# Attention, routing and experts on one core: routing tables into PSUM, v pooling of three batches onto GpSimd, and 14 TensorE products without a reader

## The diff under test

VectorE pools v of batch 0 only; batches 1 to 3 are pooled by GpSimd in three pairwise additions per pair of heads, placed between its first 12 weight chunks. GpSimd scatters rows in groups of three or two between further chunks, and SyncE waits for each turn's rows by a semaphore of its own. The small tables of the picks and of the block lists (`tmp`, `logit`, `rev`, `region0`, `e8`, `at_end` and others) lie in PSUM instead of SBUF. The 1e-9 and the factor 8 of the normalisation are put into an additional row of `v_pool` and into its ones column, so `normalise` has one operation fewer per tile. The first three turns pick one step later, ahead of that step's pooling and normalisation. For the last tile the gates are made ahead of its rows. Block 0 waits for the rows of turn 0 alone. During the last picks TensorE does 14 products of 128x512 into a bank that nobody reads, in five groups, each started by one step of the picks.

```diff
-EARLY_TURNS = 2
-EARLY_SENT = 2 * TURN_FROM[EARLY_TURNS]
-MID_SENT = 2 * TURNS[EARLY_TURNS]
+FIRST_SENT = 2 * TURNS[0]
+EARLY_SENT = 2 * TURNS[1]
+MID_SENT = 2 * TURNS[2]
+LATE_SENT = 2 * TURNS[3]
...
+        one = TURN_MAX * EXPERTS
+        ranks, tmp, noisy, logit = (ps[:, G_BANK, n * one:(n + 1) * one].rearrange("p (t e) -> p t e", e=EXPERTS)
+                                    for n in range(4))
+        is_pick = ps[:, G_BANK, 0:2 * TILES * EXPERTS].rearrange("p (t k e) -> p t k e", k=2, e=EXPERTS)
+        row_if = ps[0:1, G_BANK, 0:table].rearrange("p (b e) -> p b e", e=EXPERTS)
+        rev = ps[:, G_BANK, table:table + one].rearrange("p (t e) -> p t e", e=EXPERTS)
+        e8 = ps[:, G_BANK, table + one:table + one + 8 * EXPERTS].rearrange("p (j e) -> p j e", e=EXPERTS)
+        region0 = ps[:, G_BANK, table + one + 64:table + one + 72]
+        totals = ps[:, G_BANK, table + one + 72:table + one + 80]
+        next_top = ps[:, G_BANK, table + one + 80:table + one + 80 + TURN_MAX]
+        at_end = ps[0:1, AT_BANK + 1, 0:table].rearrange("p (b e) -> p b e", e=EXPERTS)
...
+            sp.wait_ge(x_sent_first, 16 * FIRST_SENT)
+            sp.sem_inc(first_landed, 1)
+            for n in range(CHUNKS + RING, CHUNKS + RING + 3):
+                load_w(n)
             sp.wait_ge(x_sent_early, 16 * EARLY_SENT)
             sp.sem_inc(early_landed, 1)
-            for n in range(CHUNKS + RING, CHUNKS + RING + 2):
+            for n in range(CHUNKS + RING + 3, CHUNKS + RING + 7):
                 load_w(n)
             sp.wait_ge(x_sent_mid, 16 * MID_SENT)
             sp.sem_inc(mid_landed, 1)
-            for n in range(CHUNKS + RING + 2, CHUNKS + RING + 4):
+            for n in range(CHUNKS + RING + 7, CHUNKS + RING + 9):
                 load_w(n)
-            sp.wait_ge(x_sent_late, 16 * (2 * TILES - EARLY_SENT - MID_SENT))
+            sp.wait_ge(x_sent_late, 16 * LATE_SENT)
+            sp.sem_inc(first_landed, 1)
             sp.sem_inc(early_landed, 1)
             sp.sem_inc(mid_landed, 1)
-            for n in range(CHUNKS + RING + 4, 2 * CHUNKS):
+            for n in range(CHUNKS + RING + 9, 2 * CHUNKS):
...
+            def pool_v(u):
+
+                pool.wait_ge(v_in[u % VRING], 16 * (u // VRING + 1))
+                done = 2 * (u - PAIRS)
+                raw = v_raw[:, u % VRING, :].rearrange("p (k c) -> p k c", c=2)
+                pool.tensor_tensor(v_two[:, :], raw[:, :, 0], raw[:, :, 1], ALU.add).then_inc(v_paired, 1)
+                pool.wait_ge(v_paired, done + 1)
+                two = v_two[:, :].rearrange("p (k c) -> p k c", c=2)
+                pool.tensor_tensor(v_four[:, :], two[:, :, 0], two[:, :, 1], ALU.add).then_inc(v_paired, 1)
+                pool.wait_ge(v_paired, done + 2)
+                pool.wait_ge(v_summed, PAIRS)
+                pool.wait_ge(v_mapped, 2 * (u // PAIRS - 1) + u % PAIRS // 2 + 1)
+                four = v_four[:, :].rearrange("p (k c) -> p k c", c=2)
+                pool.tensor_tensor(v_sum[:, u % PAIRS, :], four[:, :, 0], four[:, :, 1], ALU.add).then_inc(v_summed, 1)
...
             for n in range(SPLIT_FIRST):
                 split_chunk(n)
-            n = SPLIT_FIRST
-            for turn in range(EARLY_TURNS):
-                rows = rows_of(turn)
-                for at in range(0, len(rows), 2):
-                    send_rows(turn, rows[at:at + 2])
-                    if n < CHUNKS:
-                        split_chunk(n)
-                        n += 1
-            rows = rows_of(EARLY_TURNS)
-            send_rows(EARLY_TURNS, rows[0:4])
-            pool.wait_ge(slots_ready, len(TURNS))
-            pool.wait_ge(x_sent_early, 16 * EARLY_SENT)
-            for turn, rows in ((EARLY_TURNS, rows[4:]), (EARLY_TURNS + 1, rows_of(EARLY_TURNS + 1))):
-                for at in range(0, len(rows), 2):
-                    split_next(1, n - CHUNKS, second_chunk(n - CHUNKS), 2 * STAGE)
+                for u in POOL_V.get(n, ()):
+                    pool_v(u)
+            rows = rows_of(0)
+            for n in range(SPLIT_FIRST, CHUNKS):
+                at = (n - SPLIT_FIRST) * 3
+                send_rows(0, rows[at:at + 3])
+                split_chunk(n)
+            rows = rows_of(1)
+            n = 0
+            for at in range(0, len(rows), 3):
+                send_rows(1, rows[at:at + 3])
+                if at + 3 < len(rows):
+                    pool.wait_ge(x_sent_first, 16 * FIRST_SENT)
+                    split_next(1, n, second_chunk(n), 2 * STAGE)
                     n += 1
-                    send_rows(turn, rows[at:at + 2])
+            rows = rows_of(2)
+            for at in range(0, len(rows), 2):
+                send_rows(2, rows[at:at + 2])
+                pool.wait_ge(x_sent_early, 16 * EARLY_SENT)
+                split_next(1, n, second_chunk(n), 2 * STAGE)
+                n += 1
+            rows = rows_of(3)
+            for at in range(0, len(rows), 2):
+                send_rows(3, rows[at:at + 2])
+                if at:
+                    pool.wait_ge(x_sent_mid, 16 * MID_SENT)
+                split_next(1, n, second_chunk(n), 2 * STAGE)
+                n += 1
...
+                if t == TILES - 1:
+                    pe.wait_ge(split, 1)
...
+            for mark, count in BUSY_AT:
+                pe.wait_ge(routed, mark)
+                for _ in range(count):
+                    pe.matmul(ps[:, V_BANK, :], w_split[:, 0:P], w_split[:, 0:BANK], start=True, stop=True)
             rank(len(TURNS) - 1)
...
-            act.wait_ge(first_known, 2)
-            load_early(0, early_landed)
+            act.wait_ge(first_known, 1)
+            load_early(0, first_landed)
             exp_gap(len(TURNS) - 1)
             copy_rows(0)
             relu(0)
             copy_h(0)
             act.wait_ge(lists_ready, 1)
+            act.wait_ge(first_known, 2)
...
                 dve.wait_ge(attended, t + 1)
-                dve.tensor_scalar(sums[:, 0, :].rearrange("p (a b) -> p a b", a=2), mixed[:, :, :, HCOLS], 1e-9, float(POOL),
-                                  ALU.add, ALU.mult).then_inc(summed, 1)
-                dve.wait_ge(summed, t * 2 + 1)
-                dve.reciprocal(sums[:, 1, :], sums[:, 0, :]).then_inc(summed, 1)
-                dve.wait_ge(summed, t * 2 + 2)
-                dve.tensor_tensor(x_rows[:, t, :].rearrange("p (a b d) -> p a b d", a=2, d=HD), mixed[:, :, :, 0:HD],
-                                  sums[:, 1, :].rearrange("p (a b) -> p a b", a=2).unsqueeze(3)
-                                  .to_broadcast([P, 2, HEADS // 2, HD]), ALU.mult)
+                dve.reciprocal(shares[:, :].rearrange("p (a b) -> p a b", a=2), mixed[:, :, :, HCOLS]).then_inc(summed, 1)
+                dve.wait_ge(summed, t + 1)
                 r = max(q for q in range(len(TURNS)) if TURN_FROM[q] <= t)
-                dve.tensor_tensor(gate_prod[:, t - TURN_FROM[r], :, :].rearrange("p e (a b) -> p a b e", a=2),
-                                  mixed[:, :, :, HD:HCOLS], sums[:, 1, :].rearrange("p (a b) -> p a b", a=2).unsqueeze(3)
-                                  .to_broadcast([P, 2, HEADS // 2, 2 * EXPERTS]), ALU.mult).then_inc(rows_made, 1)
+
+                def by_column(n):
+                    return shares[:, :].rearrange("p (a b) -> p a b", a=2).unsqueeze(3).to_broadcast([P, 2, HEADS // 2, n])
+
+                def make_rows():
+                    return dve.tensor_tensor(x_rows[:, t, :].rearrange("p (a b d) -> p a b d", a=2, d=HD),
+                                             mixed[:, :, :, 0:HD], by_column(HD), ALU.mult)
+
+                def make_gates():
+                    return dve.tensor_tensor(gate_prod[:, t - TURN_FROM[r], :, :].rearrange("p e (a b) -> p a b e", a=2),
+                                             mixed[:, :, :, HD:HCOLS], by_column(2 * EXPERTS), ALU.mult)
+
+                if t < TILES - 1:
+                    make_rows()
+                    make_gates().then_inc(rows_made, 1)
+                else:
+                    make_gates().then_inc(last_gates_made, 1)
+                    dve.wait_ge(last_gates_made, 1)
+                    dve.wait_ge(rows_made, TILES - 1)
+                    dve.tensor_reduce(gates_sb[:, 0:TURNS[r], :], gate_prod[:, 0:TURNS[r], :, :],
+                                      axis=AX.X, op=ALU.add).then_inc(gated, 1)
+                    make_rows().then_inc(rows_made, 1)
...
-                    if PLACE_AT.index(step) == EARLY_TURNS - 1:
-                        need_rows(0)
-                        need_rows(1)
+                    need_rows(PLACE_AT.index(step))
+                if step in FIRST_AT:
+                    if step == FIRST_AT[0]:
+                        dve.wait_ge(consts_in, 16)
+                        dve.wait_ge(consts_made, MADE)
+                        link(dve.tensor_copy(rev, rev_sb[:, :, :]))
+                        link(dve.tensor_copy(region0, region0_sb[:, :]))
```

(89 more changed lines are left out.)

62 lines of the change are left out of this document (32 added, 30 removed).

## The computation

```python
# attention: 4 batches, 8 heads, 576 positions, 64 columns per head
k_p = k.reshape(B, H, 72, 8, 64).mean(axis=3); v_p = v.reshape(B, H, 72, 8, 64).mean(axis=3)
attn = exp(scale * q @ k_p.T - max); attn = attn / (sum(attn) + 1e-09)
x = (attn @ v_p)                                   # 2304 x 512
# experts: w1 8 x 512 x 1024, w2 8 x 1024 x 512
noisy_logits = x @ w_gate + log1p(exp(x @ w_noise)) * noise     # 2304 x 8
top2 = the two largest of each token; top2_w = softmax over these two
out[token] += top2_w * (relu(x @ w1[e]) @ w2[e])   # for both e of top2
# dense network: w_in 512 x 2048, w_out 2048 x 512
h = out @ w_in; y = maximum(0.01 * h, h) @ w_out
```

## The kernel as it stood

| | |
|---|---|
| time, median of 3 runs | 1077.89 us (1076.13 to 1080.1) |
| the profiled execution's own time | 1074.86 us |
| its span in the profile | 1072.8 us |
| busy: TensorE / VectorE / ScalarE / GpSimd | 1035.0 / 378.0 / 272.8 / 380.1 us |
| chain that ended last | PE 90%, DVE 7%, issue 2%, ACT 1% |
| mean granted TensorE clock | 0.981 of full |

### Its profile

The page is one execution under the profiler, slowest core; times in us unless marked ns, Lnnn a source line. Parts: engine busy times, 40 slices in busy tenths (PEclk is TensorE's granted clock), DMA queues, the critical chain, the costliest instruction groups (busy, mean ns, idle before and its releaser), DMA issues.

```text
span 1072.8 us, 16321 instructions
## 1 busy us (share of the span) xinstructions
PE 1035.0 (96%) x5208; PEld 872.7 (81%) x5209; DVE 378.0 (35%) x679; ACT 272.8 (25%) x498; POOL 380.1 (35%) x414
## 2 busy tenths in 40 slices
PE   5988699999999999999999999999999999999998
PEld 5887578888888888888888887888888888888887
DVE  6987734222212212122121223643324333333222
ACT  4443112222222222222222221332222222222222
POOL 3338782552809164371908308801101100000000
PEclk9988689999999999999999999999999999999999
DMA  8944462341515233241514315311101101001001
GB/s 312 344 161 165 175 194 89 109 136 60 182 42 161 83 117 120 86 156 51 174 59 147 98 49 159 117 48 40 29 12 59 40 20 60 20 1 40 1 1 39
DMA packets 53926, 106.05 MB, mean 99 GB/s; under 512 B 7424, under 2 KB 7552, under 8 KB 53888
## 3 DMA queue, kind: packets, MB, share of 16 engines
q1 hardware_dynamic: 35456, 63.59, 18.5%
q10 hardware_dynamic: 12672, 23.07, 6.4%
q0 software_dynamic: 5760, 18.88, 5.2%
HBM read 77.47 MB, written 28.05 MB: 98 GB/s over the span
## 4 chain that ended last, share of the span: by engine, by line
PE 90%; DVE 7%; issue 2%; ACT 1%; DMA 0%; SPq 0%; DVEq 0%; ACTq 0%
PE ps L665 27%; PE ps L667 26%; PE ps L666 26%; PE ps L691 3%; PE ps L672 2%; PE ps L601 1%; PE ps L623 1%; DVE maxima L1040 1%; PE ps L779 1%; DVE v_sum L1034 1%; DVE k_sum L1026 1%; PE ps L611 1%; DVE x_rows L1058 0%; DMA k_raw<-in_kT_dram 0%; PE ps L588 0%
## 5 line engine op out<-in xcount | busy, mean ns | idle before, releaser
L502 POOL TENSOR_TENSOR w_split<-w_raw,w_split 128x512 fp32r<-128x512 f32 x144 | 186.7, 1297 | 12.0
L500 POOL TENSOR_SCALAR w_split<-w_raw 128x512 fp32r<-128x512 f32 x144 | 91.3, 634 | 214.7 <-PE ps L667 210.9
L665 PE MATMUL ps<-w_split,hT_hi 128*128 (+1 forms) x344 | 139.6, 406 | 2.7 <-DVE hT_lo L1198 2.7
L665 PE MATMUL ps<-w_split,xs_hi 128*128 (+1 forms) x344 | 138.4, 402 | 2.3 <-DVE xs_lo L1191 2.3
L667 PE MATMUL ps<-w_split,hT_lo 128*128 (+1 forms) x344 | 135.6, 394 | 0.0
L666 PE MATMUL ps<-w_split,hT_hi 128*128 (+1 forms) x344 | 135.0, 392 | 0.0
L666 PE MATMUL ps<-w_split,xs_hi 128*128 (+1 forms) x344 | 134.8, 392 | 0.0
L667 PE MATMUL ps<-w_split,xs_lo 128*128 (+1 forms) x344 | 134.7, 392 | 0.0
L548 POOL DMA_INDIRECT y_in<-y_blocks,y_rows x36 | 34.8, 966 | 254.3 <-DVE x L1326 201.2
L665 PE MATMUL ps<-x_hi,w_split 128*128 128x512 f32 (+1 forms) x320 | 119.4, 373 | 0.6 <-DVE x_lo L1359 0.6
L1371 DVE TENSOR_TENSOR g_sb<-h_small,ps 128x512 f32<-128x512 f32 (+1 forms) x80 | 50.7, 634 | 192.8 <-ACT h_small L1008 191.1
(11 more groups left out here) (165 smaller groups left out, 1512.5 us busy)
## 6 DMA issues: line engine op xcount, KB each, us to landing
w_raw<-in_wall_dram SPq DMA_DIRECT2D x160, 256.0 KB
xs<-x_sorted ACTq DMA_DIRECT2D x45, 256.0 KB
y_blocks<-y_sb ACTq DMA_DIRECT2D x43, 256.0 KB, 2.0
k_raw<-in_kT_dram SPq DMA_DIRECT2D x16, 288.0 KB, 5.2
q_sb<-in_qT_dram SPq DMA_DIRECT2D x18, 256.0 KB, 4.3
v_raw<-in_vT_dram SPq DMA_DIRECT2D x16, 288.0 KB, 4.7
out_dram<-h_sb SPq DMA_DIRECT2D x10, 256.0 KB, 2.0
x_sorted<-zero_rows SPq DMA_DIRECT2D x9, 256.0 KB, 4.2
```

The source lines that it names most:

```text
L500: pool.tensor_scalar(hi, w_raw[:, a, :], 1.0, 0.0, ALU.mult, ALU.add).then_inc(split_hi, 1)
L502: pool.tensor_tensor(lo, w_raw[:, a, :], hi.bitcast(F32), ALU.subtract).then_inc(split, 1)
L665: pe.matmul(out_ap, lhs_hi, rhs_hi, start=first, stop=False)
```

## A guess before measuring

The change acts in the first 140 us, with TensorE soon the limit and its later products unchanged; 7 + 6 + 1 = 14 us off 1077.9 gives 1064 us, between 1056 and 1073 us in 8 of 10 cases.

## On the chip

Run time stayed within half a per cent, down by 0.35%.

The changed kernel takes 1071.68 us (median of 14 runs, 1069.82 to 1075.44), the kernel before, on the same chips, 1075.83 us (14 runs, 1072.25 to 1082.33). The ratio is 0.9965, with a 95% interval of 0.9951 to 0.9979: about 4 us faster, where 14 us had been forecast. The profiled execution took 1069.9 us, its span is 1068.2 us, 4.6 us under that of before.

A forecast was written before the change was run, and what follows sets the result against it.

The forecast's parts named there:

- time won ahead of the experts reaches the end nearly whole: From 140 us on, the chain is TensorE's unchanged products, so time won ahead should reach the end nearly whole.
- attention 7: Between 36 and 102 us, VectorE's relief shrinks the stretch by 7 us, since TensorE soon becomes the limit.
- clock 6: From 100 to 138 us, busier TensorE and 14 products keep the clock up: 6 us of at most 10.
- lists 1: List tables in PSUM lose most of the excess of one 1.52 us VectorE operation beside GpSimd: 1 us.
- 18 us of pooling against 30 idle microseconds: GpSimd takes on some 18 us of pooling, which its 30 idle microseconds between 36 and 102 us can hold.
- The prediction's own contrary case: Pooling delays GpSimd's splits and scatters, three batches 2 us each; blocks 3 and 4 wait: about 1084 us; slower given 0.04.
- 8.2 us off VectorE: Twelve v sums of 742 ns leave VectorE, 11 of them between 36 and 102 us: 8.2 us.

## Afterwards

### Why the prediction was wrong

**The main cause.** The prediction said that time won ahead of the experts reaches the end nearly whole, since TensorE's products behind are the same. That step failed. The change brings TensorE to block 2 of the experts 10.5 us earlier, but block 3 needs rows of all four turns, and the last scatter on GpSimd ended at 143.48 us instead of 144.07. TensorE waited 3.9 us and then worked at half clock for some products; 4.7 us of lead were left at block 4 and 4.6 at the end. With two splits moved ahead of the last two scatters the wait grew to 9.0 us and the kernel was 5.9 us slower than the changed one (ratio to before 1.002); with three fewer splits in front of the last scatter the wait was gone and it was 6.2 us faster (0.9907). Neither touches anything that TensorE does before block 3. From `up` of block 0 until TensorE transposes block 4's rows the kernel before needs 45.9 us, the changed one 46.9, and these two 52.8 and 41.3: the better clock and the wait cancel in the changed kernel. Without the wait the kernel is 10 us faster than before and not 14, so the three terms of the sum (attention 7, clock 6, lists 1) were together some 4 us too large as well. From block 4 on every profile needs the same 904.7 to 904.8 us: a lead that is still there at block 4 does reach the end whole. What the prediction left out is the first blocks of the experts.

**What GpSimd can hold.** The prediction set 18 us of pooling against 30 idle microseconds between 36 and 102 us and found room. The pooling took 17 us (12 times 0.67, 0.43 and 0.31 us), and the room was there, up to 70 us. But 25.4 of these 30.6 idle microseconds lay ahead of the first scatter; from there to the end of the last, GpSimd was busy for 61.1 of 75.1 us before and 60.4 of 72.5 us after, most of the rest being gaps of 0.15 to 0.3 us ahead of each scatter. The sum asked whether GpSimd's work fits, and not when its last scatter ends. The first one started 2.0 us later than before. The prediction's own contrary case, blocks 3 and 4 waiting for their rows, named this place, but priced it as a delay of GpSimd (1084 us), where an unmoved GpSimd is enough to cap a gain.

**Attention, forecast 7 us.** The last `attend` ended 5.7 us earlier. Close to the forecast, but in part by luck. The prediction took 8.2 us off VectorE between 36 and 102 us, with 11 of the 12 v sums in that stretch. Three of the twelve stand ahead of it, one at 26.65 and two from 30.61 us on, so the stretch has nine, 6.7 us, and VectorE's busy time there fell by 5.1 us. The nine in the kernel before:

```profile
L1034 DVE TENSOR_REDUCE v_sum<-v_raw x9: 741/742/743, 35.3 to 84.6; 128x72 f32<-128x576 f32 x9
```

And the end of attention moves from one execution to the next. In the profiles of the five kernels whose edits act only behind it (GpSimd's last 14 scatters, or the 14 products), the last `attend` ended at 105.2, 106.4, 107.9, 108.5 and 110.3 us, between 6.0 and 1.0 us ahead of the kernel before, of which there is one profile. With v pooled on VectorE again, `attend` ended only 0.7 us later in the profiled execution, at a better clock, while the kernel was 5.6 us slower, by way of GpSimd's later scatters. How much of the 5.7 us is VectorE's relief and how much the clock that an execution happens to get between 60 and 105 us is open.

**The clock, forecast 6 us, and the lists, forecast 1 us.** Together 10.5 less 5.7, that is 4.8 us by block 2 instead of 7. The granted clock between 100 and 138 us rose from 0.62 to 0.87, and taking the 14 products out delayed block 2 by 4.6 us. At the end this is worth nothing measurable (1072.15 us without the products, 1071.68 with them), because block 3 waits in one case and not in the other. With the last fourteen scatters one after the other block 3 does not wait either, and there too the kernels with and without the products are only 0.5 us apart (1072.67 and 1073.16), with ScalarE held up in both profiles; with fewer splits between the scatters, the fastest order, it was not run. So no run shows the products' worth at the end. The lists got shorter by more than the 1 us of the forecast, though not all of it by PSUM. In the timeline of the changed kernel the operation that took 1.52 us takes 0.52, and so do its neighbours:

```profile
119.42 0.52 DVE L1315 TENSOR_TENSOR probsT<-bnum,ps 1x360 f32<-1x360 f32 x1
...
119.97 0.52 DVE L1316 TENSOR_TENSOR probsT<-probsT,ps 1x360 f32<-1x360 f32 x1
```

These two were 0.82 and 1.52 us before, when splits ran beside them; here only scatters did. From the first to the last list operation VectorE needed 7.7 us instead of 11.0. Of these 3.3 us, 1.05 is a conversion that was not moved to PSUM: it took 1.23 us beside a split before and 0.18 us now, with no split beside it. So how much PSUM brought and how much GpSimd's other order is open. `down` of block 0 follows its `up` after 8.3 us instead of 11.6; 1.8 of that is `up` itself at the better clock, and without the 14 products it is 10.5 us.

**The last picks did not get shorter.** From the last `attend` to `up` of block 0 it is 11.0 us before and 11.1 after. TensorE's ranking and turning there gained 1.0 us from the full clock, and one operation of the picks gave it back. It is in the timeline of all engines:

```profile
111.68 1.29 POOL L549 TENSOR_TENSOR w_split<-w_raw,w_split 128x512 fp32r<-128x512 f32 x1
111.77 1.24 DVE L1201 TENSOR_TENSOR picked<-picks 128x24 f32<-128x24 f32 x1
...
117.41 1.29 POOL L549 TENSOR_TENSOR w_split<-w_raw,w_split 128x512 fp32r<-128x512 f32 x1
...
117.72 0.22 DVE L1305 TENSOR_TENSOR probs<-tri,ps 128x64 f32<-128x64 f32 x1
```

`picked` has two inputs in SBUF, both parts of the tile `picks`, which was not moved to PSUM; it took 1.24 us and ended within 0.05 us of GpSimd's split, which had started before it. Before, the same shape took 0.18 us, with only scatters on GpSimd, and it took 0.18 us after too in the kernel with v on VectorE, where no split stood beside it. The last row, with one input in PSUM, ran in the middle of such a split and took 0.22, as its counterpart before did without one (0.23). The Trainium skill, page "SBUF — State Buffer", section "Who interferes with whom", states that a VectorE instruction with two SBUF inputs contends with a GpSimd instruction that reads SBUF, that the ports which the two share are an exclusive lock, and that the order of issue decides who blocks. The trace agrees, with 1.24 us against 0.18. The change runs splits beside the last picks, which the kernel before did not, so part of what the tables in PSUM save there is a cost that the change itself brings; no run puts the tables back in SBUF to measure it.

### What to carry to other kernels

When a serial stage is shortened, list every stream that the next stage waits for, and ask of each when its last item comes, not whether its engine has idle time. Here the lead on TensorE was worth only what the last of 36 scatters on GpSimd allowed, and moving three 2 us weight splits, with the loads of their chunks, behind that scatter was worth more (6.2 us) than the whole change (4 us). A part that shows no effect when taken out, such as the 14 products, may be hidden behind the other stream: it was worth 4.6 us at block 2 and nothing at the end. And where executions differ ahead of the place that an edit touches, compare the stretch behind that place: one pair of profiles put the kernel with fewer splits 3.3 us ahead, while the stretch from `up` of block 0 to block 4 gave 5.6 us, near the 6.2 us of the medians.

### What the runs showed of the hardware that was not expected

ScalarE stood still for 8.7 us, with TensorE idle for 6.9 us behind it, in a kernel that sent its last fourteen indirect DMAs without a split between them, and for 1.5 us in a second kernel of that order; the profile names no engine as the one that ended the wait, and the cause is open. With a split after every second pair the one profile does not show it, and the kernel took 0.9907 instead of 0.997 of the time before. The granted clock between 80 and 105 us was 0.80 in one profile and 1.00 in another, with TensorE busy for 21.6 and 21.3 of the 25 us (159 and 192 instructions), and 10 to 14 runs of one kernel lay 5 to 9 us apart; the kernel with fewer splits between the scatters had the narrowest times, 1.6 us over 6 runs, which may be chance.
